# Attention: the six transposes of a tile's exponentials placed one at a time between products

**Trace summary.** One profiled execution on the slowest core, in us unless ns is written; L12 is line 12 of the kernel. 1 busy time (PEld: TensorE's weight loads), 2 busy tenths in 40 slices (PEclk: granted clock), 3 DMA queues, 4 the chain that ended last, 5 costly groups with the idle time before them and its releaser, 6 DMA issues.

```text
span 701.8 us, 12587 instructions
## 1 busy us (share of the span) xinstructions
PE 681.6 (97%) x4127; PEld 622.4 (89%) x4127; DVE 574.2 (82%) x1079; ACT 458.7 (65%) x935; POOL 273.2 (39%) x475
## 2 busy tenths in 40 slices
PE   7999999999999998799999999999999999999997
PEld 6899999999999987799999988989999988788886
DVE  5999999999899998997667799666667766699994
ACT  4888888889888879845454446434343445477881
POOL 6455555545755586683232232132222002013211
PEclk9999999999999999999999999999999998999999
DMA  4031231314031000312221221611033437789991
GB/s 137 25 101 38 89 89 26 91 53 151 24 91 25 23 24 1 121 54 67 91 61 61 61 90 61 238 63 61 31 91 103 141 128 250 294 298 377 380 335 36
DMA packets 43716, 78.60 MB, mean 112 GB/s; under 512 B 3961, under 2 KB 22401, under 8 KB 43648
## 3 DMA queue, kind: packets, MB, share of 16 engines
q1 hardware_dynamic: 42064, 73.89, 32.1%
q0 software_dynamic: 1280, 3.65, 1.5%
q10 hardware_dynamic: 304, 0.20, 0.1%
HBM read 63.99 MB, written 8.39 MB: 103 GB/s over the span
## 4 chain that ended last, share of the span: by engine, by line
PE 57%; DVE 4%; ACT 2%; issue 2%; POOL 0%; POOLq 0%; ACTq 0%; DVEq 0%
PE psum L793 23%; PE psum L814 14%; PE psum L941 6%; PE psum L981 6%; PE psum L834 1%; PE psum L879 1%; PE psum L958 1%; DVE w_split L1357 1%; PE psum L698 1%; PE psum L825 1%; ACT x_ops L1053 1%; DVE x_ops L1333 1%; ACT exps L1032 1%; PE psum L684 1%; DVE tokens L1450 0%
## 5 line engine op out<-in xcount | busy, mean ns | idle before, releaser
L793 PE MATMUL psum<-x_ops,w_split 128*128 128x384 f32 x1008 | 187.5, 338 | 5.6 <-DVE u L1450 1.6
L793 PEld LDWEIGHTS psum<-x_ops,w_split 128*128 128x128 f32 x1008 | 176.2, 188 | 12.9 <-DVE tokens L1450 2.2
L1357 DVE TENSOR_TENSOR w_split<-weight_raw,w_split 128x512 fp32r<-128x512 f32 (+1 forms) x158 | 138.8, 915 | 0.9 <-ACT w_split L1066 0.9
L1066 ACT CAST w_split<-weight_raw 128x512 fp32r<-128x512 f32 (+1 forms) x158 | 107.5, 726 | 17.2 <-PE psum L814 17.2
L1025 ACT CAST et_hi<-psum 128x384 fp32r<-128x384 f32 x192 | 87.8, 493 | 31.1 <-PE psum L684 30.8
L1307 DVE CUSTOM_DVE_ANT_0 masked<-psum,penalty 128x768 f32<-128x768 f32 x96 | 91.4, 952 | 15.9 <-DVE penalty L1298 7.6
L1316 DVE TENSOR_TENSOR et_lo<-psum,et_hi 128x384 fp32r<-128x384 f32 x192 | 97.3, 547 | 5.3 <-ACT et_hi L1025 4.6
L1032 ACT ACTIVATE exps<-masked,row_bias 128x768 f32<-128x768 f32 x96 | 91.7, 956 | 5.9 <-DVE row_bias L1307 5.9
L684 PE MATMUL psum<-ident,exps 128*128 128x128 f32 x576 | 92.2, 274 | 2.5 <-DVE et_lo L1316 2.0
L814 PE MATMUL psum<-w_split,act_hi 128*128 128x512 f32 x288 | 90.8, 396 | 0.0
L1700 POOL TENSOR_TENSOR weight_raw<-weight_raw 128x256 f32<-128x256 f32 x24 | 19.4, 807 | 156.2 <-DVE w_split L1357 87.4
(11 more groups left out here) (196 smaller groups left out, 1272.8 us busy)
## 6 DMA issues: line engine op xcount, KB each, us to landing
weight_raw<-in_moe_w_dram SPq DMA_DIRECT2D x46, 512.0 KB, 5.4
weight_raw<-in_moe_w_gate_dram SPq DMA_DIRECT2D x12, 512.0 KB, 3.5
weight_raw<-in_moe_w_val_dram SPq DMA_DIRECT2D x12, 512.0 KB, 3.6
weight_raw<-in_moe_w_out_dram SPq DMA_DIRECT2D x12, 512.0 KB, 3.6
q_lh<-q_hl SPq DMA_DIRECT2D x30, 192.0 KB, 2.9
xs<-in_moe_w_dram SPq DMA_DIRECT2D x9, 512.0 KB, 5.6
raw_more<-in_moe_w_dram SPq DMA_DIRECT2D x9, 512.0 KB, 5.5
v_raw<-in_v_dram SPq DMA_DIRECT2D x8, 384.0 KB, 4.6
```

Of the source, the lines that this page charges most:

```text
L793: m = pe.matmul(psum[:, bank_of(at), 0:HALF], weight(i + of_sums, part)[:, w], x_ops[:, n, x_part, kk], start=(n in (0, 1, 4) and kk == 0 ...
L1066: act.copy(weight(i, 0)[:, cols], raw_of(i)[:, cols]).then_inc(s_hi)
L1357: dve.tensor_tensor(weight(i, 1)[:, cols], raw_of(i)[:, cols], weight(i, 0)[:, cols].bitcast(f32), ALU.subtract).then_inc(s_lo)
```

**Timings so far.**

- median of 3 runs: 702.82 us (701.71 to 706.12)
- profiled execution: 703.59 us, its span 701.8 us
- TensorE matmul busy: 681.6 us (97%), 4127 instructions
- TensorE weight load busy: 622.4 us (89%)
- VectorE busy: 574.2 us (82%)
- ScalarE busy: 458.7 us (65%)
- TensorE busy in 60 to 120, 120 to 180, 180 to 240 us: 60.00, 59.73, 59.61 of 60 us each
- VectorE busy in the same stretches: 56.37, 55.27, 52.85 us
- ScalarE busy in the same stretches: 50.74, 54.78, 50.70 us
- granted TensorE clock in them: 1.00

**Computes.**

```python
mask = q_bucket[:, :, :, None] == k_bucket[:, :, None, :]
scores = scale * np.matmul(q, k.transpose(0, 1, 3, 2))
scores = np.where(mask, scores, -1000000000.0)
scores = scores - np.max(scores, axis=-1, keepdims=True)
attn = np.exp(scores)
attn = attn / (np.sum(attn, axis=-1, keepdims=True) + 1e-09)
return np.matmul(attn, v).astype(np.float32)
...
x = _moe_ref(x=x, **moe_kwargs)
return _moe2_ref(x=x, **moe2_kwargs)
```

**Patch.**

`scores`, `transpose_exps` and `values` are taken apart into functions that issue one instruction each, with their waits at the first and their signals at the last. The loop on TensorE issues the three turns of a tile's first half behind the first product of the second score step, behind the second product, and behind the `AFTER` preparation. The three turns of the second half come no longer at the end of that turn of the loop but in the next one: behind each of the two products of its first score step, and behind its first value product. The programs of the other engines are unchanged.

```diff
@@ -656,48 +656,60 @@
                                   ident_b[:, :], start=True, stop=True)
                 m.then_inc(s_prep)
 
-        def scores(u, step):
+
+        def score_product(u, step, n):
             h, j = divmod(u, NB)
             s = h % 2
             bank, half = (0, 0) if u % 2 == 0 else (1, 1)
             half = half if step == 0 else 1 - half
-            if j == 0 and step == 0:
-                pe.wait_ge(s_prep_act, n_copy(h, QT1))
-                if h == 0:
-                    pe.wait_ge(s_first_lh_out, 2)
-                else:
-                    pe.wait_ge(s_swap[s], n_swap(h))
-            if u >= 2 - step:
-                pe.wait_ge(s_masked, u - 1 + step)
-            o = score_ps[:, bank + half, 0:HALF]
-            keys = k_hl[:, s, half * HALF:(half + 1) * HALF]
-            pe.matmul(o, q_lh[:, s, j * P:(j + 1) * P], keys, start=True, stop=False)
-            pe.matmul(o, q_hl[:, s, j * P:(j + 1) * P], keys, start=False, stop=True).then_inc(s_score)
-
-        def transpose_exps(u, half):
-            if half == 0:
-                pe.wait_ge(s_exp, u + 1)
-            if u >= 1:
-                pe.wait_ge(s_et_lo, 2 * (u - 1) + half + 1)
-            for i in range(HB):
-                c = half * HALF + i * P
-                m = pe.transpose(et_ps[:, half, i * P:(i + 1) * P], exps[:, u % 3, c:c + P], ident[:, :])
-            m.then_inc(s_et)
-
-        def values(g, part):
+            if n == 0:
+                if j == 0 and step == 0:
+                    pe.wait_ge(s_prep_act, n_copy(h, QT1))
+                    if h == 0:
+                        pe.wait_ge(s_first_lh_out, 2)
+                    else:
+                        pe.wait_ge(s_swap[s], n_swap(h))
+                if u >= 2 - step:
+                    pe.wait_ge(s_masked, u - 1 + step)
+            m = pe.matmul(score_ps[:, bank + half, 0:HALF], (q_lh, q_hl)[n][:, s, j * P:(j + 1) * P],
+                          k_hl[:, s, half * HALF:(half + 1) * HALF], start=(n == 0), stop=(n == 1))
+            if n == 1:
+                m.then_inc(s_score)
+
+        def scores(u, step):
+            score_product(u, step, 0)
+            score_product(u, step, 1)
+
+
+        def transpose_block(u, half, i):
+            if not 0 <= u < UNITS:
+                return
+            if i == 0:
+                if half == 0:
+                    pe.wait_ge(s_exp, u + 1)
+                if u >= 1:
+                    pe.wait_ge(s_et_lo, 2 * (u - 1) + half + 1)
+            c = half * HALF + i * P
+            m = pe.transpose(et_ps[:, half, i * P:(i + 1) * P], exps[:, u % 3, c:c + P], ident[:, :])
+            if i == HB - 1:
+                m.then_inc(s_et)
+
+
+        def value_product(g, part, n):
+            if not 0 <= g < GROUPS:
+                return
             h = g // 2
-            if part == 0:
+            i, low = 2 * part + n // 2, n % 2
+            if part == 0 and n == 0:
                 pe.wait_ge(s_et_lo, 2 * (g * GROUP + GROUP))
                 pe.wait_ge(s_split, n_split(h, "v"))
                 if g >= 1:
                     pe.wait_ge(s_ov, g)
                 else:
                     pe.wait_ge(s_vec_out, 1)
-            for i in (2 * part, 2 * part + 1):
-                for n, et in enumerate((et_hi, et_lo)):
-                    m = pe.matmul(o_ps[:, 0:HALF], v_split[:, h % 3, i], et[:, g % 2, i],
-                                  start=(i == 0 and n == 0), stop=(i == NB - 1 and n == 1))
-            if part == 2:
+            m = pe.matmul(o_ps[:, 0:HALF], v_split[:, h % 3, i], (et_hi, et_lo)[low][:, g % 2, i],
+                          start=(i == 0 and low == 0), stop=(i == NB - 1 and low == 1))
+            if part == 2 and n == 3:
                 m.then_inc(s_pv)
 
         def turn_group(g):
@@ -741,26 +753,35 @@
         scores(0, 1)
         for u in range(LOOPS):
             h, j, g, part, prepare = loop_at(u)
+
+
             if u + 1 < UNITS:
-                scores(u + 1, 0)
+                score_product(u + 1, 0, 0)
+            transpose_block(u - 2, 1, 0)
+            if u + 1 < UNITS:
+                score_product(u + 1, 0, 1)
+            transpose_block(u - 2, 1, 1)
             if prepare and BEFORE[j] is not None:
                 prep_head(h + 1, BEFORE[j])
-            if 0 <= g < GROUPS:
-                values(g, part)
+            value_product(g, part, 0)
+            transpose_block(u - 2, 1, 2)
+            for n in range(1, 4):
+                value_product(g, part, n)
             if j == 5 and token_step(h, j) is not None:
                 transpose_tokens(0, token_step(h, j), prep_space(("tokens", token_step(h, j))))
             if u + 1 < UNITS:
-                scores(u + 1, 1)
-            if 0 <= u - 1 < UNITS:
-                transpose_exps(u - 1, 0)
+                score_product(u + 1, 1, 0)
+            transpose_block(u - 1, 0, 0)
+            if u + 1 < UNITS:
+                score_product(u + 1, 1, 1)
+            transpose_block(u - 1, 0, 1)
             if prepare and AFTER[j] is not None:
                 prep_head(h + 1, AFTER[j])
             if j == 3 and token_step(h, j) is not None:
                 transpose_tokens(0, token_step(h, j), prep_space(("tokens", token_step(h, j))))
+            transpose_block(u - 1, 0, 2)
             if part == 0 and 0 <= g - 1 < GROUPS - 1:
                 turn_group(g - 1)
-            if 0 <= u - 1 < UNITS:
-                transpose_exps(u - 1, 1)
             if u == 1:
                 pe.wait_ge(s_vload, 2 * DMA)
                 pe.transpose(o_ps[:, 0:2 * KD], vectors_raw[:, :], ident[0:2 * KD, 0:2 * KD]).then_inc(s_vec)
```

**Predicted.** The prediction took TensorE's stream to bound the attention stage: 0 us for turns placed singly plus short stalls of 0 to 4 us, likeliest 1 us above before, gave 704 us, between 695 and 715.

**Effect.** Change in run time: +3.5%.

The kernel takes 727.56 us (726.03 to 730.42, 4 runs) against 702.27 us before (701.55 to 706.12, 4 runs): ratio 1.0346, 95% interval 1.0317 to 1.0376. That is slower by about 24 us, or 0.25 us for each of the 96 tiles.

The account below looks back on a forecast made before the run.

Parts of the forecast that it names:

- That TensorE sets the pace and only its stream could shorten the stage: Attention stage, 60 to 240 us: TensorE idles 0.5 us before 393 exponential transposes, so only its own stream can shorten it.
- That a turn alone costs as much as one in a group, 0.11 us: TensorE's exponential transposes: 0.107 us each in a group, the same 0.11 us alone, so 0 us over 96 tiles.
- I expect short stalls, 0 to 4 us in all: Attention stage: later second-half turns and lost first-half slack cause stalls of 0 to 4 us; likeliest 1 us above before.
- The chain: Second half's turns end 0.5 to 1.2 us later, delaying cast and subtraction; ScalarE's 0.36 us idle per tile absorbs only part.
- That the first half's earlier turn leaves no slack: First half's first turn comes one product earlier, at 158.37 us, exactly when the subtraction it waits for ends.
- The way to the other side that I gave: Later casts and subtractions hold TensorE 0.12 us per tile, 12 us, giving 715 us; slower by over 1% had chance 0.28.

**Why the prediction was wrong.**

I predicted no change, 704 us within 695 to 715 us, and the change made the kernel 3.46% slower (727.56 us).

**The main cause.** The second half of each tile's turns is finished too late: its third turn stands behind the next head's preparation and a value product. With that one turn moved ahead of both and all else as changed, the kernel took 710.86 us, 0.93% over before in place of 3.46%. ScalarE and VectorE wait for that half in the middle of their fixed order (ScalarE's cast at 157.73 us comes after 0.71 us idle, and copies, exponentials and the next cast follow it). So the subtractions come late that give TensorE back the buffer of turned blocks, and the copies that free its banks. TensorE's weight loads wait 19.5 us in 180 us of the attention instead of 4.6 us: 8.2 us before turns of exponentials, 5.8 us before value products, 4.5 us before the preparation. The difference from before is the 0.25 us per tile that was lost.

**That TensorE sets the pace and only its stream could shorten the stage: right.** It explains why there was nothing to win, and I should have drawn the other half of it: an engine with 0.5 us of idle time ahead of 393 turns has no reserve for a later answer either.

**That a turn alone costs as much as one in a group, 0.11 us: right, nearly to the 0.01 us.** After the change one turn and one score product together take 0.29 us (156.52 to 156.81); the price from the trace before is 0.28 us (0.107 us for a turn, 0.174 us for a product, from five of them between 154.78 and 155.65 us). The 0.01 us on each of five pairs would be 5 us over 96 tiles at most. With the first half placed singly and the second left as it was, the kernel was 0.30% slower; with the second half together in its late place and no turn alone, it took 733.50 us. The Trainium skill, in "TensorE: Matmul & The Clock Gate", section "Back-to-back issue gap", says that the spacing of matmuls is set by the weight load and the matmul together. No run here takes the two apart; the rows show only that the price of the pair hardly depends on where the turn stands.

**"I expect short stalls, 0 to 4 us in all": the step that failed.** The chain was the right one: the second half's turns end 0.5 to 1.2 us later, its cast and subtraction with them, and ScalarE's idle time of 0.36 us per tile absorbs only a part. The size did not follow from it. 0.5 us less 0.36 us leaves 0.14 us at every tile, 13 us over 96 tiles, and that from the shortest delay; 0 to 4 us stood there without a reason. The loss was about 24 us. ScalarE's timelines, 60 to 240 us, show what was absorbed. At the same place of a head's preparation, before the change, the two casts of a tile started 0.66 us apart:

```profile
94.50 0.48 ACT L1025 CAST et_hi<-psum 128x384 fp32r<-128x384 f32 x1 [0.27 <-PE psum L684]
95.16 0.48 ACT L1025 CAST et_hi<-psum 128x384 fp32r<-128x384 f32 x1 [0.17 <-PE psum L684]
```

After it they start 1.19 us apart (156.54 and 157.73 us), the second after 0.71 us idle. Summed over all tiles of the stretch, ScalarE's idle time ahead of a second half's cast was about 5 us and became about 34 us, 0.08 and 0.56 us a tile. Ahead of a first half's cast it was about 18 us and became about 3 us, 0.28 and 0.05 us a tile. So most of the idle time that lay behind the delayed cast, up to the next tile's first, was taken, 0.23 us a tile; the other 0.25 us of the 0.48 us is the loss.

Two things more were missing from the sum. VectorE's reserve was not counted: its idle time ahead of the mask fell from 11.6 to 2.5 us in the stretch, ahead of the subtractions it rose from 2.8 to 27.2 us, and TensorE's largest group of waits, 8.2 us before turns of exponentials, goes back to the subtractions. And the delay was priced once and not followed round the ring: the preparation waits for a bank that ScalarE's copy frees, that copy stands behind the late cast, and the late turn stands behind the preparation. How much this ring added is not shown apart. With the three turns together, 0.35 us later than before but ahead of the preparation, the kernel took 706.67 us, 0.50% slower; behind the preparation and a value product, 733.50 us, 4.22% slower. The shorter delay is nearly absorbed, the longer one is not.

**That the first half's earlier turn leaves no slack: right and small.** With that half alone placed singly the kernel took 706.22 us, about 2 us more.

**The way to the other side that I gave was the right one at half its size.** It was that later casts and subtractions hold TensorE 0.12 us at every tile, for 715 us; measured were 0.25 us and 727.56 us.

The Trainium skill, same page, section "Architectural detail: the array is 16× 32×32, not 1× 128×128", says that ScalarE's and VectorE's queues are strictly first in, first out. The traces agree: ScalarE sat idle 0.71 us before the late cast, up to 157.73 us, while the copy behind it already had its input (three turns recorded from 155.90 to 156.39 us) and ran only at 158.11 us. Yet casting that half behind the copy and the exponentials gave 726.91 us, no gain: the waits for the copies vanished, and TensorE waited 13.2 us for the later subtractions, which free the buffer of turned blocks.

**What to carry to other kernels.**

When work is spread out on a full engine, look at where the last piece that signals lands, not at the pieces: moving one 0.11 us turn ahead of a preparation and one product was worth 18 us of 727. Before spreading, follow the signal round the whole ring, to the engine that waits, through what stands behind it in order, and back to the first engine's next wait; if the late piece stands behind something that waits for that answer, expect the delay to come back in the next turn. Take the idle time that lies behind the delayed step, subtract it from the delay, and multiply what is left by the number of turns: here, read after the fact, 0.48 us less 0.23 us, 96 times.

**What the runs showed of the hardware that was not expected.**

A turn in a group of three and a turn alone between long products cost the stream nearly the same, 0.28 us and 0.29 us for a turn with its product, at a granted clock of 1.00. The busy time of TensorE rose from 681.6 to 695.2 us while it waited more and its stream was no slower: a matmul's recorded end (0.34 us behind its start, where the next can start after 0.17 us) covers the first part of each wait, so that column cannot be compared across kernels that wait differently. And in the late place the three turns together were slower than singly, 733.50 us against 726.38 us; the weight loads' waits for ScalarE's copy of q_hl (6.9 us against 4.3 us) and before the value products (9.5 us against 6.9 us) show where, not why.
